# A float32 SwiGLU and hard-swish kernel: matmuls on 128 rows become pairs on the upper and the lower 64 rows

**Profiler page.** The page is one execution under the profiler, slowest core; times in us unless marked ns, Lnnn a source line. Parts: engine busy times, 40 slices in busy tenths (PEclk is TensorE's granted clock), DMA queues, the critical chain, the costliest instruction groups (busy, mean ns, idle before and its releaser), DMA issues.

```text
span 1335.7 us, 16058 instructions
## 1 busy us (share of the span) xinstructions
PE 1299.3 (97%) x5644; PEld 1049.3 (79%) x5644; DVE 903.7 (68%) x1353; ACT 684.2 (51%) x1181; POOL 61.2 (5%) x46
## 2 busy tenths in 40 slices
PE   2989999999999999999999999999999999999998
PEld 1668888888888888888888888888888888888876
DVE  7888675766767566675766767667675766764565
ACT  2654645545364554645545364554645545364555
POOL 6533000000000000000000000000000000000000
PEclk9899999999999999999999999999999999999999
DMA  6321001010010100001010010100001010000000
GB/s 172 105 88 50 1 0 42 0 41 0 0 41 0 41 0 12 29 0 41 0 41 0 0 41 0 41 0 6 36 0 41 0 41 0 0 12 1 12 12 13
DMA packets 11660, 32.10 MB, mean 24 GB/s; under 512 B 1144, under 2 KB 4856, under 8 KB 11512
## 3 DMA queue, kind: packets, MB, share of 16 engines
q1 hardware_dynamic: 11640, 31.84, 7.3%
HBM read 25.55 MB, written 6.29 MB: 24 GB/s over the span
## 4 chain that ended last, share of the span: by engine, by line
PE 93%; DVE 4%; ACT 1%; issue 1%; DMA 1%; SPq 0%; ACTq 0%; DVEq 0%
PE up_bank L739 11%; PE up_bank L736 11%; PE up_bank L738 11%; PE up_bank L740 11%; PE up_bank L737 11%; PE acc_main L808 8%; PE acc_main L809 8%; PE acc_main L810 8%; PE acc_tail L812 8%; PE acc_tail L811 8%; DMA window<-in_x_dram 1%; DVE prod_even L527 1%; DVE hid_lo L640 1%; PE acc_main L834 1%; PE acc_main L822 1%
## 5 line engine op out<-in xcount | busy, mean ns | idle before, releaser
L420 ACT CAST hid_hi<-hidden 128x512 fp32r<-128x512 f32 x448 | 278.1, 621 | 455.4 <-DVE hidden L632 245.8
L640 DVE TENSOR_TENSOR hid_lo<-hidden,hid_hi 128x512 fp32r<-128x512 f32 x448 | 313.9, 701 | 210.4 <-ACT hid_hi L420 207.5
L736 PE MATMUL up_bank<-in_hi,up_hi 128*128 128x512 f32 x638 | 255.7, 401 | 2.4 <-DVE hidden L632 2.2
L739 PE MATMUL up_bank<-in_tail_hi,up_tail 128*128 128x512 f32 x638 | 252.5, 396 | 0.0
L738 PE MATMUL up_bank<-in_hi,up_lo 128*128 128x512 f32 x638 | 252.3, 395 | 0.0
L740 PE MATMUL up_bank<-in_tail_lo,up_tail 128*128 128x512 f32 x638 | 252.2, 395 | 0.0
L737 PE MATMUL up_bank<-in_lo,up_hi 128*128 128x512 f32 x638 | 252.1, 395 | 0.0
L632 DVE TENSOR_TENSOR hidden<-hidden,up_bank 128x512 f32<-128x512 f32 x192 | 131.9, 687 | 136.4 <-PE up_bank L740 134.3
L635 DVE SCALAR_TENSOR_TENSOR hidden<-hidden,up_bank 128x512 f32<-128x512 f32 x256 | 175.0, 683 | 44.3 <-ACT hidden L409 42.0
L409 ACT ACTIVATE hidden<-up_bank,half_col 128x512 f32<-128x512 f32 x256 | 175.9, 687 | 33.4 <-PE up_bank L740 31.1
L406 ACT ACTIVATE hidden<-up_bank 128x512 f32<-128x512 f32 x192 | 114.9, 598 | 127.4 <-PE up_bank L740 124.8
(11 more groups left out here) (85 smaller groups left out, 953.4 us busy)
## 6 DMA issues: line engine op xcount, KB each, us to landing
window<-in_x_dram SPq DMA_DIRECT2D x14, 960.0 KB
out_dram<-out_rows SPq DMA_DIRECT2D x16, 384.0 KB, 2.3
stage<-in_moe_w_out_dram SPq DMA_DIRECT2D x7, 384.0 KB, 3.4
window<-in_x_dram SPq DMA_DIRECT2D x4, 472.5 KB
taps<-in_weight_gen_dram SPq DMA_DIRECT2D x1, 1568.0 KB, 12.2
stage<-in_moe_w_in_dram SPq DMA_DIRECT2D x4, 256.0 KB, 3.0
stage<-in_moe_w_in_dram SPq DMA_DIRECT2D x8, 128.0 KB, 2.8
stage<-in_moe_w_gate_dram SPq DMA_DIRECT2D x3, 256.0 KB, 2.7
```

The source lines that it names most:

```text
L420: nc.scalar.copy(hid_hi[:, n % RING, :], buf).then_inc(s_hid_hi, 1)
L640: nc.vector.tensor_tensor(hid_lo[:, n % RING, :], hidden[:, n % 2, :], as_f32(hid_hi[:, n % RING, :]), ALU.subtract).then_inc(s_hid_lo, 1)
L736: nc.tensor.matmul(dst[:, :], up_hi[y][:, c], a["hi"][:, :], start=True, stop=False)
L739: nc.tensor.matmul(dst[:, :], up_tail[y][:, c], a["tail_hi"][:, :], start=False, stop=False)
```

**Old kernel.**

- median of three runs: 1338.13 us (1337.91 to 1338.24)
- span of the profiled execution: 1335.7 us
- PE busy: 1299.3 us, 97% of the span
- weight loads busy: 1049.3 us
- DVE busy: 903.7 us, 68%
- ACT busy: 684.2 us, 51%
- POOL busy: 61.2 us
- DMA: 32.10 MB, mean 24 GB/s

**Computes.**

```
attn: w = softmax(weight_gen) over 7 taps; out[s] = sum_k w[s,k] * x[s-6+k]   # x: (2, 4096, 192), 8 heads
moe:  g = x @ w_gate;  v = x @ w_val;  x = (silu(g) * v) @ w_out              # 192 -> 1536 -> 192
moe2: h = x @ w_in;    out = (h * clip(h + 3, 0, 6) / 6) @ w_out              # 192 -> 2048 -> 192
```

**Change tried.** Each matmul on 128 rows becomes two on 64 rows, one on rows 0 to 63 (`LOW`) and one on rows 64 to 127 (`HIGH`), which stand next to one another in PE's order and write different PSUM banks. The two halves of one product add into the same bank, at different times: a wait of PE on its own matmuls (`s_halves`, `s_down_half`, `s_down`) stands between them.

With 64 rows to a matmul the tail of an up product needs three half matmuls (hi*hi, lo*hi, hi*lo) where two full ones stood. So two up products take 18 half matmuls, which is nine pairs, where ten full matmuls stood. A down product stays at ten half matmuls. A gated tile is one step (`gated_step`, 28 half matmuls), two plain tiles are one step (`plain_step`, 38). Tail weights are laid out anew as `up_tail_hi` and `up_tail_lo`, with two products' tails on the two halves of the rows; the weights then come in 24 pieces.

The transposes are on halves of rows too: 12 of them with 64 columns in place of 6 with 128. The main and tail accumulators of a layer are one tensor of two banks. The last output transposes go to the other layer's banks.

ACT and DVE work in another order: ACT bends tile n and then rounds tile n - 1 (`bend`, `round_hi`); DVE multiplies tile n and then subtracts for tile n - 1. `LAG` is 4. `input1_lo` waits for both parts of `input1_hi` and is spread over tiles N1 + 7 and N1 + 8. The hand-made start of blocks 0 and 1 (`up_early`) is gone. The warm-up is 66 pairs, which begin as soon as the first piece of weights is rounded. PE's periods are all written out, with no loop; the other engines keep theirs.

On PE in the gated stage, before: one tile n and the down product of tile n - 3 (`up_bank0` is the gate's bank, `up_bank1` the value's).

The core of the diff:

```diff
-LAG = 3
-WARM_UPS = 12
-WARM_AT = 9
+LAG = 4
+WARM_SLOTS = 66
...
+            def up_main(half, dst, y, col, product, first=False):
+                w = (up_hi, up_lo, up_hi)[product][y]
+                a = inp[y][("hi", "hi", "lo")[product]]
+                return nc.tensor.matmul(dst[:, :], w[lane[half], col:col + P], a[lane[half], :],
+                                        start=first and product == 0, stop=False)
...
+            def down_tail(half, n, product):
+                y, k, tiles = layer_tile(n)
+                a = (hid_hi, hid_lo)[product]
+                return nc.tensor.matmul(acc[y][1], dn_tail[y][lane[half], k, :], a[lane[half], n % RING, :],
...
+            def up_ready(at):
+                i, kind, n = steps[at]
+                if at >= 2:
+                    pe.wait_ge(s_hidden, tiles_by[at - 2])
...
+            def up_halves(at):
+                y, (even, even_col), (odd, odd_col), _ = operands(at)
+                up_ready(at)
+                for product in range(3):
+                    up_main(LOW, even, y, even_col, product, first=True)
+                    mm = up_main(HIGH, odd, y, odd_col, product, first=True)
+                mm.then_inc(s_halves, 1)
...
+            def gated_step(i, n, di, d):
...
+                up_halves(at)
+                wait(pe, s_down, tile_no(di, d))
+                down_ready(di, d)
+                down_main(LOW, d, 0)
+                down_tail(HIGH, d, 0)
...
+                down_main(LOW, d, 2).then_inc(s_down_half, 1)
+                pe.wait_ge(s_halves, at + 1)
+                up_main(HIGH, gate, y, gate_col, 0)
+                up_main(LOW, val, y, val_col, 0)
...
+            def plain_step(i, j, c, d):
...
+                down_main(LOW, c, 2)
+                down_ready(i, d)
+                down_tail(HIGH, d, 0)
+                down_main(LOW, d, 0)
+                down_tail(HIGH, d, 1)
+                down_main(LOW, d, 1)
+                pe.wait_ge(s_halves, at + 1)
+                up_main(HIGH, even, y, even_col, 0)
+                down_main(LOW, d, 2).then_inc(s_down_half, 1)
...
+                up_tail(HIGH, even, y, col, 2).then_inc(s_first, 1)
+                up_tail(LOW, odd, y, col, 1)
+                pe.wait_ge(s_down_half, down_steps[0])
+                down_main(HIGH, c, 0)
+                up_tail(LOW, odd, y, col, 2).then_inc(s_first, 1)
...
-                for n in tile_range(i):
-                    tile(i, n)
-
+                tiles = tile_range(i)
+                for n in tiles:
+                    bend(i, n)
+                    if n > tiles[0] or carried:
+                        round_hi(i, n - 1)
```

More of the change, by code:

```diff
@@ L24 @@
+import itertools
 from contextlib import ExitStack
@@ new lines, in _ @@
+            LOW, HIGH = 0, 1
+            lane = halves
+            steps = [(i, "gated", n) for i in range(BLOCKS + 1) for n in range(N1 if i < BLOCKS else 0)]
+            steps += [(i, "plain", j) for i in range(1, BLOCKS + 1) for j in range(N2 // 2)]
+            steps.sort(key=lambda step: (step[0], step[1] == "plain", step[2]))
+            number = {step: at for at, step in enumerate(steps)}
+            tiles_by = list(itertools.accumulate(1 if kind == "gated" else 2 for _, kind, _ in steps))
@@ new lines, in layer_tile, with down_main @@
+            def layer_tile(n):
+                return (1, n, N1) if n < N1 else (2, n - N1, N2)
+            def down_main(half, n, product):
+                y, k, tiles = layer_tile(n)
+                w, a = (dn_hi, dn_lo, dn_hi)[product][y], (hid_hi, hid_hi, hid_lo)[product]
+                return nc.tensor.matmul(acc[y][0], w[lane[half], k, :], a[lane[half], n % RING, :],
+                                        start=half == LOW and product == 0 and k == 0,
+                                        stop=half == HIGH and product == 2 and k == tiles - 1)
@@ new lines, in period @@
+                if i == 0:
+                    transpose_input(1)
+                    for n in range(N1 - LAG, N1):
+                        down_alone(i, n)
+                    return
+                for j in range(N2 // 2):
+                    if i < BLOCKS or j >= 2:
+                        plain_step(i, j, N1 + 2 * j - LAG, N1 + 2 * j - LAG + 1)
+                    elif j == 0:
+                        up_alone(number[i, "plain", j])
+                        transpose_output(i - 2)
+                    if j == 3 and i + 1 < BLOCKS:
+                        transpose_input(i + 1)
@@ L865, in _ @@
+                if i == BLOCKS:
+                    for n in range(TILES - LAG, TILES):
+                        down_alone(i, n)
+            pe.wait_ge(s_w_hi, 1)
+            for r in range(WARM_SLOTS):
+                for half in (LOW, HIGH):
+                    nc.tensor.matmul(up_bank[2 + half][:, :], up_hi[1][lane[half], 0:P], up_hi[1][lane[half], 0:COLS],
+                                     start=True, stop=True)
             pe.wait_ge(s_const, 1)
             transpose_input(0)
-            periods(pe, period)
+            for i in range(BLOCKS + 1):
+                period(i)
```

369 lines of the change are left out of this document (225 added, 144 removed).

**Outcome.** Run time went down by 3.5%.

The changed kernel takes **1290.78 us** (1290.51 to 1291.44, four runs) against 1338.02 us for the kernel before in the same comparison (1337.01 to 1338.24): a ratio of 0.9649, interval 0.9636 to 0.9663. The profiled execution took 1291.44 us and its span is 1289.5 us. The forecast was 1292 us with a span of 1290.0. The total is right to 0.1%; two of its terms are wrong by some ten microseconds each, in opposite directions, and most of what follows is about them.

A forecast was written before the change was run, and what follows sets the result against it. PE's matmul slots bound the kernel; slots -74.2, stalls +15, transposes +10.5, start and end +3 sum to -45.7, a span of 1290.0, and with 2.4 us to the median 1292 us; range 1245 to 1376.

The forecast's parts named there:

- What bounds the kernel: PE, busy 97% of the span: its matmul slots of 0.232 us count, 5440 of them making 1262 us.
- The pair takes one slot: On PE, two 64-row halves together take 0.232 us, so 320 slots fewer bring -74.2 us.
- loads and matmuls go in turn: On PE, strict alternation gives a pair a lower bound of 0.218 us, 0.014 us inside a slot.
- Rivals C and D: PE pairs slower: C pays the extra twice, 0.251 us, median 1376, chance 0.12; D no overlap, some 2460 us, chance 0.10.
- Self-waits zero: PE's waits on its own matmuls cost nothing; the one on `s_halves` has 0.16 us to spare.
- gated stage free: Gated steps: DVE's 2.95 us is covered by PE's 14 slots, 3.25 us, so no cost.
- Stalls in the plain stage: Delays of ACT or DVE beyond 0.21 us slack stop PE: 1.0 us a period, +15 us (0 to 45).
- Transposes: On PE, 12 halves for 6 in 32 groups: 0 to 21 us more, middle taken, +10.5.
- if two share that time, nothing: Lower end of the transposes' cost: two halves taking one transpose's 0.108 us add 0 us.
- Start and end: First product later without `up_early` +2.1, clock stretch 0 to -2, last two tiles +0.7: sum +3 (0 to +5).
- the straight-line periods 0 and 1 ran at the same slot: First two periods on PE: the unrolled program, `LAG` and ring wait cost nothing that a row shows.
- the pieces of weights are fewer and come no later: Weight loading at the start: no delay expected from it, no cost added.

The follow-up runs named there:

- the cut: Convolution steps 5 to 16 of block 1 done on 8 columns: changed kernel 1283.27 us, ratio 0.9586; kernel before 1334.21 us, ratio 0.9969.
- 3 + 3: Changed kernel plus unread 64-row matmuls behind the warm-up, three lower then three upper, six times: 0.227 us from pair to pair.
- 20 + 20: Stretch of the same run, 20 lower then 20 upper 64-row matmuls: first upper 16 slots after the first lower.

**Why the prediction was right, point by point.**

**What bounds the kernel: right.** PE's slots set the time, and taking 320 of them away paid.

**The pair takes one slot: right in size (0.2333 us for 0.232), half right in mechanism.** That the two halves stream at the same time was right. Wrong was that loads and matmuls go in turn, with a fixed offset of half a slot and 0.014 us to spare: each half has a stream of its own, the loads overlap, and the offset between the halves is anything from 3 ns to half a slot. Rivals C and D, on which hung the whole chance of a slower kernel, stood on in-turn issue. A chance of 0.22 for that was fair as long as no row showed a half, but the earlier trace rows said less than I made of them: they are loads for the same rows. With the paces as measured, slots are worth 5120 x 0.2333 - 5440 x 0.2323 = -69.2 us, not -74.2: a slot is 0.0010 us longer than before.

**Self-waits zero, gated stage free: right in the steps.** There are no waits of PE on itself in a step, and a gated step is 3.27 us for 3.25. The sum left out `down_alone`, where `s_down` stands ahead of every tile: 11 waits, 3.6 us in all.

**Stalls in the plain stage: right cause, nearly the right size.** The loop through the two buffers is 2.13 us for 2.05, and the stalls 1.22 us a period for 1.0, through PE waiting for `hid_lo`, the largest where the tail subtractions stand, at the place and in the size (0.67 for 0.55) that the sum gave. They stand at three places of a period and not two, and with four buffers all but one wait of 0.6 us is gone.

**Transposes: the term that was mis-sized.** I had 0.65 us a group before, something between 0.65 and 1.3 now, and took +10.5 us. A period's overhead over its slots is 80.32 - 340 x 0.2323 = 1.34 us before, for two groups, and 75.33 - 320 x 0.2333 = 0.67 us with halves and four buffers. So a group went from 0.67 to 0.33 us, -10.7 us over 32 groups. The step that failed is "if two share that time, nothing": I counted 12 halves as at best the time of 6 full ones, and overlooked that each has only 64 columns. The bound should have reached below nothing.

**Start and end: mis-sized the other way.** +3 was forecast. Of the 320 slots fewer, 260 lie in the 13 periods, 49.5 ahead of the first mark (685 became 635.5, counted in the traces) and 10.5 behind the last (335 became 324.5). Ahead of the mark, slots are worth 635.5 x 0.2333 - 685 x 0.2323 = -10.9 us, the stalls of one plain stage +1.2 and three groups of transposes -1.0, yet the mark came 0.3 us later: 11 us were lost, 10.2 of them by 87.47.

Two steps of the prediction failed here. The first is "the straight-line periods 0 and 1 ran at the same slot". In period 0, DVE and not PE was already close to last. Stretches of before and after there:

```profile
40.00:80.00 40.00, 37.55 (x153) 27.83 (x153) 36.07 (x38) 27.55 (x44) 25.90 (x18) 1.00 0.35 99
```

```profile
40.00:86.00 46.00, 32.99 (x264) 23.87 (x260) 37.25 (x39) 27.12 (x46) 29.04 (x20) 1.00 0.37 105
```

Before, PE is busy 94% and DVE 90%; after, PE 72% and DVE 81%. DVE's operations are long beside POOL's here, in the kernel before as well as after, as this one of the changed kernel shows against the 0.68 us of other periods:

```profile
59.57 1.78 DVE L671 TENSOR_TENSOR hid_lo<-hidden,hid_hi 128x512 fp32r<-128x512 f32 x1
```

The earlier trace rows had DVE busy 52.53 of 60.00 us and POOL 28.66; I read only the clock in them. PE waits for DVE's multiply 10 times here, 17.4 us in all, where before it was 4 times, 3.6 us.

The second is "the pieces of weights are fewer and come no later". DMA from 30 to 90 us, before and after (KB each, us from issue to landing), then the timeline of ACT, changed kernel:

```profile
stage<-in_moe_w_val_dram SPq DMA_DIRECT2D x1, 256.0 KB, 2.6
```

```profile
stage<-in_moe_w_val_dram SPq DMA_DIRECT2D x1, 256.0 KB, 8.2
```

```profile
51.71 0.62 ACT L407 CAST up_hi<-stage 128x512 fp32r<-128x512 f32 x1 [4.05 <-DMA stage<-in_moe_w_val_dram]
```

A piece lands at 51.7 us, 8.2 us after its issue. ACT waits 4.05 us for it with the next bend behind it, DVE waits for the bend, and PE's longest pause, 2.66 us up to 53.60, ends with DVE's multiply. The next pause, 1.72 us up to 58.84, follows the exponentials and their table loads on ACT (53.35 to 57.47). Both pauses stay when the convolution is cut (2.78 and 1.72 us), as do two earlier ones of 1.62 and 0.67; together that is 6.8 us, near the 5.9 that stayed with the cut. Before, PE's one pause in this part, up to 54.39, is 0.18 us. The missing `up_early` is not among the causes: the changed kernel is through with the up products of its first two tiles at 40.40, and the kernel before starts the last two matmuls of these at 40.59 and 40.83. No run took away the late weights or the exponentials, so how much each would give back is not shown. The new order asks for DVE's `hid_lo` of the tile before, so a late DVE also holds back ACT's next bend: the order alone cost 2.2 us ahead of the first mark in the kernel before, and four buffers gave 3.6 us there, stalls of the plain stage included.

The end took 2.5 us more although 10.5 slots fewer lie in it. By slots (-2.1), stalls (+1.2) and transposes (-1.0) it should take 1.9 less, so 4.4 us were lost: 2.6 are waits of PE on itself in `down_alone`, and 1.8 stay open.

**The sum.** Slots -69.2, transposes -10.7, stalls 15 x 1.22 = +18.3, and the remainder to -46.2, start and end, +15.4. Forecast were -74.2, +10.5, +15 and +3. Errors of -21 and +12 with two small ones of +5 and +3 cancel, so the 1292 is better than its working, and that is luck. The one gain that was forecast and lies hidden is in the first two periods, where slots went and nothing was won.

The expectations failed at four places: that the old order would be faster (it is 32 us slower, for the extras add up there), that matmuls go strictly in order, that the short warm-up would cost 1 to 3 us (nothing), and that transposes on 128 rows would cost 22 us (15.5).

**What to carry to other kernels.**

A contraction with padded rows can be cut into two halves of 64 rows with different tiles on them: a pair costs one slot, and the transposes beside it should be halves too, since every change of mode costs 0.21 us and halves are cheaper anyway. When the bounding engine gets faster, sum up the buffer loops of the others anew before the run: here 0.1 us of slack per tile was left (2.22 us on PE, 2.13 on the loop), the order of two operations was worth 32 us and two more buffers 20 us, though neither was worth anything before the change. Read the first period by itself; an engine that is only 68% busy overall can be last there, and a piece of weights that lands late stops ACT, DVE and PE one after another.

**What the hardware showed that was not expected.**

- Matmuls on different halves of the rows are two streams: they start 3 to 4 ns apart or up to half a slot apart, at the same 0.233 us a pair, and their weight loads run at the same time: pairs of 128 columns come 0.112 us apart, full ones as well.
- A matmul starts ahead of some three or four waiting matmuls of the other half: with 3 + 3 all are paired, with 20 + 20 the first upper one is beside the 17th lower one.
- A change between matmuls on 64 and on 128 rows costs 0.21 us.
- Of 13 pauses of PE of 2.5 us in the plain stage, one a period, 4 were followed by a stretch at the lower clock, with pairs 0.43 us apart, and 9 were not; a period with it is about 1.4 us longer. The pauses of the changed kernel there, up to 0.79 us from start to start, never were.
